# Dense stage: VectorE takes the next g before the low part of this one, sums its outputs bank by bank, and the token splits move

## The chip, the cores and the metric

The kernel runs on one core of a Trainium2 chip. The metric is the time of one execution on the device in microseconds (us), lower is better; a time is the median of several runs.

## The reference, cut to what matters

Attention, a layer of eight experts with one chosen for each token, and a dense layer are computed one after the other, in float32. The change is in the dense layer alone, whose tokens are the experts' outputs:

```python
def _moe2_ref(x, w_in, w_out):          # x (2304, 512), w_in (512, 2048), w_out (2048, 512)
    h = x @ w_in
    g = h - np.tanh(h)
    return (g @ w_out).astype(np.float32)
```

## The kernel before

`dense` works through the 2304 tokens in 9 groups (`GROUPS`) of 256 (two tiles of 128, `GT`), and in each group through 8 pairs (`KP`) of 128-wide slices of the 2048 hidden features. A pair is a **step**; `pair_of(step)` gives its group g and its place m in it, and there are 72. Each engine has its own program, written out in order, with semaphores between them.

Float32 products are made from two parts: a number is split into a high part (`fp32r`) and the low rest, and three matmuls (high x high, high x low, low x high) stand for one. ScalarE makes the high part, VectorE the low one by subtraction.

A step goes through these stages.

- `up(step)` on PE: h = y w_in for two slices, 24 matmuls, into one of three PSUM banks (`DEPTH`). PE runs it three steps ahead: in iteration s of PE's loop stand `up(s+3)`, then `down(s)`.
- `read_h` on ScalarE reads h four times (magnitude, tanh, a square, a relu); `bend_h` on VectorE makes tanh's polynomial from it (L1958, L1961, L1967). There is one buffer `mag`, so `read_h(s+1)` waits for `bend_h(s)`.
- `take_g` on VectorE (L1976): g = h - curve, into `g_raw`, which has two buffers (step % 2). It waits for `g_used`, which `down` of the step before last raises, since `g_lo` lies in the same memory as `g_raw`.
- `combine` on GpSimd (L1922 to L1927), from group 1 on: four sums and differences of g's quarters. From there on `down` is a Strassen-like product in 7 block products instead of 8 (`PRODUCTS`), which come out in four PSUM banks (`m_ps`). Group 0 uses plain products.
- `split_g` on ScalarE (L1837), the high part of the 7 operands; `split_lo` on VectorE (L1985), the low part.
- `down(step)` on PE: 21 matmuls into `m_ps`, summed over the 8 steps of a group.

At the end of a group ScalarE copies one product (`copy_m1`, group 0: `evac_first`), VectorE's `collect` adds the others in seven dependent additions into `o_sb` (the same memory as `y_sb`, so the trace writes `y_sb<-m_ps`), SyncE stores it. PE's `down` of the next group's first step waits for `post_step`, bank by bank (`BANK_FREE`).

The tokens of group g+1 are prepared while group g runs: GpSimd's `gather` fetches them by index once the output of the group before is stored (behind `combine` of place m = 2), ScalarE's `gate_y` scales them (m = 2), PE transposes them (`turn_y`, m = 3 and 4), ScalarE and VectorE split them (`split_y`, L1803 and L1992, m = 3 and 4), and PE's `up` of the next group, begun at m = 5, waits for `y_split`. In group 1 ScalarE and VectorE also split sums of w_out's blocks (`split_t`, L1854 and L2012).

Nothing but these programs' order and the semaphores sets what runs when: each engine takes its instructions in the order written, and a waiting one holds all behind it.

Of the kernel before, what the change touches and what calls it, by code (L numbers as in the profile page):

```python
# [11 lines left out]
ALU = mybir.AluOpType  # L12
# [8 lines left out]
D = H * DH  # L21
# [1557 lines left out]
            (S4, W22, 3, 0))  # L1579
PLAIN = ((G11, 0, 0, 0), (G21, 1, 0, 0), (G12, 0, 2, 2), (G22, 1, 2, 2))  # L1580
POSTS = 7
RING_Y = 6
BANK_FREE = (2, 3, 6, 7)


def dense(nc, w_out, id_sb, y_dram, w_hi, w_lo, w_at, free_at, pos_i, gate, out):
# [7 lines left out]
    with ExitStack() as ctx:  # L1594
        def sem(name):
            return ctx.enter_context(nc.semaphore(name))
# [54 lines left out]
        glo_done = sem("glo_done")  # L1651
        g_used = sem("g_used")
        m1_copied = sem("m1_copied")
        post_step = sem("post_step")
        o_stored = sem("o_stored")
        block = ctx.enter_context(nc.Block())
# [51 lines left out]
        def _(pe):  # L1708
# [44 lines left out]
            def down(step):  # L1753
                g, m = pair_of(step)
                r = step % 2

                pe.wait_ge(glo_done, step + 1)
                if g == 1:

                    pe.wait_ge(wo_split, KP + m + 1)  # L1760
                for a, w, bank, side in PRODUCTS:
                    if m == 0 and side == 0:
                        if g > 1:

                            pe.wait_ge(post_step, posts_of(g - 2) + BANK_FREE[bank])
                        elif bank < GT:

                            pe.wait_ge(first_out, bank + 1)
                    terms = ((g_hi[r][:, a - 1, :], wo_hi[m]), (g_hi[r][:, a - 1, :], wo_lo[m]), (g_lo[r][:, a, :], wo_hi[m]))
                    for h, (rows, cols) in enumerate(terms):  # L1770
                        op = nc.tensor.matmul(m_ps[:, bank, side, :], rows, cols[:, w, :],  # L1771
                                              start=m == 0 and side == 0 and h == 0, stop=m == KP - 1 and h == 2,
                                              skip_group_check=True)
                op.then_inc(g_used, 1)

            turn_y(0, 0)
# [15 lines left out]
        def _(act):  # L1792
# [69 lines left out]

            def copy_m1(g):

                act.wait_ge(g_used, (g + 1) * KP)
                if g == GROUPS - 1:

                    act.wait_ge(o_stored, 16 * g)
                nc.scalar.activation(o_sb[:, 1, 0:HALF_D], m_ps[:, 0, 0, :], ACT.Identity).then_inc(m1_copied, 1)

            act.wait_ge(bias_set, 1)
            for m in range(EARLY):
# [6 lines left out]
            split_g(0)  # L1879
            for step in range(LAST_PAIR):  # L1880
                g, m = pair_of(step)
                if m == 0 and g == 1:
                    evac_first()
                elif m == 0 and g > 1:
                    copy_m1(g - 1)
                if step + 2 < LAST_PAIR:
                    read_h(step + 2)
                if step + 1 < LAST_PAIR:
                    split_g(step + 1)
                if step + EARLY < KP:  # L1890
                    split_w(step + EARLY)
# [4 lines left out]
                if g + 1 < GROUPS:  # L1896
                    if m == 2:
                        gate_y(g + 1)
                    if m >= KP - DEPTH - 2 and m < KP - DEPTH:
                        split_y(g + 1, m - (KP - DEPTH - 2))  # L1900
            copy_m1(GROUPS - 1)

        @block.gpsimd
        def _(pool):
# [40 lines left out]
            for step in range(KP, LAST_PAIR):  # L1945
                g, m = pair_of(step)
                combine(step)
                if m == 2 and g + 1 < GROUPS:
                    gather(g + 1)

        @block.vector
        def _(dve):
# [59 lines left out]
                nc.vector.tensor_tensor(wo_lo[m][:, at, :], wo_raw[m][:, at, :], wo_hi[m][:, at, :].bitcast(F32),  # L2012
                                        ALU.subtract).then_inc(wo_split, 1)

            def collect(g):
                first = [o_sb[:, 1, 0:HALF_D], o_sb[:, 1, HALF_D:D], o_sb[:, 0, 0:HALF_D], o_sb[:, 0, HALF_D:D]]
                o11, o12, o21, o22 = first
                done = posts_of(g - 1)

                dve.wait_ge(m1_copied, g)  # L2020
                nc.vector.tensor_tensor(o12, m_ps[:, 1, 1, :], o11, ALU.add).then_inc(post_step, 1)
                dve.wait_ge(post_step, done + 1)
                nc.vector.tensor_tensor(o11, m_ps[:, 0, 1, :], o11, ALU.add).then_inc(post_step, 1)
                nc.vector.tensor_tensor(o22, m_ps[:, 1, 0, :], o12, ALU.add).then_inc(post_step, 1)
                dve.wait_ge(post_step, done + 3)
                nc.vector.tensor_tensor(o21, m_ps[:, 2, 0, :], o22, ALU.add).then_inc(post_step, 1)
                nc.vector.tensor_tensor(o12, m_ps[:, 2, 1, :], o12, ALU.add).then_inc(post_step, 1)
                dve.wait_ge(post_step, done + 4)
                nc.vector.tensor_tensor(o22, m_ps[:, 2, 1, :], o22, ALU.add).then_inc(post_step, 1)
                dve.wait_ge(post_step, done + 5)  # L2030
                nc.vector.tensor_tensor(o12, m_ps[:, 3, 0, :], o12, ALU.add).then_inc(post_step, 1)

            nc.vector.memset(bend_bias[:], BEND_BIAS)
            nc.vector.memset(end_bias[:], -TANH_END).then_inc(bias_set, 1)
# [8 lines left out]
            take_g(1)  # L2043
            for step in range(LAST_PAIR):
                g, m = pair_of(step)
                if m == 0 and g > 1:
                    collect(g - 1)
                if step + 2 < LAST_PAIR:
                    bend_h(step + 2)
                if step + 1 < LAST_PAIR:  # L2050
                    split_lo(step + 1)
                if step + EARLY < KP:
                    split_w(step + EARLY)
# [1 line left out]
                    split_t(step + EARLY - KP)  # L2055
                if g + 1 < GROUPS and m >= KP - DEPTH - 2 and m < KP - DEPTH:
                    split_y(g + 1, m - (KP - DEPTH - 2))
                if step + 2 < LAST_PAIR:
                    take_g(step + 2)
                if 0 < step <= KP:  # L2060
                    split_t1(step - 1)
            collect(GROUPS - 1)


def build(nc, a, out):
# [83 lines left out]
```

## Time and profile before

| | |
|---|---|
| time, median of 3 runs | 1059.85 us (1058.54 to 1060.08) |
| the profiled execution's own time | 1059.43 us |
| its span | 1057.6 us |
| granted TensorE clock, mean | 0.98 |
| busy: PE / VectorE / ScalarE / GpSimd | 976.7 / 644.9 / 585.8 / 603.4 us |
| PE's waits from 630 us on, for `y_lo` | 9.3 us |

The span runs from the first to the last instruction in the profile; the execution's own time is a little longer. The attention and the experts take the first 630 us or so, the dense stage the rest. Busy is the time in which an engine worked; a wait is named by the instruction that ended it (`PE hd_ps L1735 <- DVE y_lo L1992`: PE's matmuls into `hd_ps` waited for VectorE's write of `y_lo`). DVE is VectorE, ACT ScalarE, POOL GpSimd. Matmuls overlap: one takes 0.28 us in the rows, but one starts every 0.12 us.

### The profile page before, as it was taken

To read this page: it belongs to the slowest core of one execution; us is meant where nothing else is said; L and a number is where in the kernel's file an instruction comes from. 1 tells how busy PE (TensorE), PEld (TensorE's weight loads), DVE (VectorE), ACT (ScalarE), POOL (GpSimd) and SP (SyncE) were. 2 spreads that over 40 slices of the span, in tenths; PEclk is the share of its full clock that TensorE was granted. 3 is DMA by queue.
4 is the path that set the end of the run, shared out by engine and by line. 5 is a ranking of instruction groups with operands and counts; after the bars stand their busy time and mean duration, and the time that the engine had idled before them with its cause. 6 is when DMAs were issued, how large, how long until landed. Compare 5 with 4: busy or idle time off the path is not lost. (4 is left out here: it accounts for less than half of the span.)

```text
span 1057.6 us, 20502 instructions
## 1 busy us (share of the span) xinstructions
PE 976.7 (92%) x6840; PEld 902.4 (85%) x6841; DVE 644.9 (61%) x1120; ACT 585.8 (55%) x1148; POOL 603.4 (57%) x515
## 2 busy tenths in 40 slices
PE   3899999999998799999999949998999999999995
PEld 2889899899997678888888848898999999999994
DVE  5677777777776851111111127977877778778774
ACT  2677777777776642232222226876666566566652
POOL 1998878888720159579958038053435544454442
PEclk9899999999999899999999979999999999999998
DMA  8767565565742365324441041010100101001000
GB/s 248 193 190 201 172 168 161 170 185 161 255 122 72 134 236 179 120 82 147 142 120 60 23 148 71 1 41 1 42 21 20 41 2 40 21 22 35 7 22 20
DMA packets 55945, 108.32 MB, mean 102 GB/s; under 512 B 17984, under 2 KB 23616, under 8 KB 53568
## 3 DMA queue, kind: packets, MB, share of 16 engines
q1 hardware_dynamic: 49088, 89.93, 29.0%
q0 software_dynamic: 3440, 11.27, 3.3%
q10 hardware_dynamic: 3344, 6.13, 1.7%
q8 instruction: 48, 0.79, 0.3%
q14 instruction: 25, 0.20, 0.1%
HBM read 61.89 MB, written 17.03 MB: 75 GB/s over the span
## 5 line engine op out<-in xcount | busy, mean ns | idle before, releaser
L1735 PE MATMUL hd_ps<-y_hi,w_hi 128*128 128x256 f32 x576 | 163.0, 283 | 9.3 <-DVE y_lo L1992 9.3
L1922 POOL TENSOR_TENSOR g_raw<-g_raw 128x128 f32<-128x128 f32 x64 | 44.2, 691 | 212.9 <-DVE g_raw L1976 212.8
L1735 PE MATMUL hd_ps<-y_hi,w_lo 128*128 128x256 f32 x576 | 161.6, 281 | 0.0
L1735 PE MATMUL hd_ps<-y_lo,w_hi 128*128 128x256 f32 x576 | 161.5, 280 | 0.0
L1771 PE MATMUL m_ps<-wo_hi,g_hi 128*128 128x256 f32 x448 | 129.0, 288 | 6.2 <-DVE g_lo L1985 5.3
L1837 ACT ACTIVATE g_hi<-g_raw 128x896 fp32r<-128x896 f32 x64 | 61.0, 954 | 122.8 <-POOL g_raw L1927 122.8
L1771 PE MATMUL m_ps<-wo_hi,g_lo 128*128 128x256 f32 x448 | 126.9, 283 | 0.0
L1771 PE MATMUL m_ps<-wo_lo,g_hi 128*128 128x256 f32 x448 | 126.6, 282 | 0.0
L1040 DVE TENSOR_REDUCE neg_max<-ps 128x1 f32<-128x576 f32 x144 | 108.0, 750 | 29.6 <-PE ps L586 27.1
L1056 DVE TENSOR_TENSOR pt_lo<-ps,pt_hi 128x512 fp32r<-128x512 f32 x144 | 99.3, 690 | 42.8 <-ACT pt_hi L803 41.0
L803 ACT ACTIVATE pt_hi<-ps 128x512 fp32r<-128x512 f32 x144 | 87.0, 604 | 59.4 <-PE ps L633 58.0
L1735 PEld LDWEIGHTS hd_ps<-y_hi,w_hi 128*128 128x128 f32 x576 | 109.7, 190 | 11.8 <-DVE y_lo L1992 11.3
L1985 DVE TENSOR_TENSOR g_lo<-g_raw,g_hi 128x896 fp32r<-128x896 f32 (+1 forms) x72 | 76.7, 1066 | 58.1 <-ACT g_hi L1837 58.1
L1735 PEld LDWEIGHTS hd_ps<-y_lo,w_hi 128*128 128x128 f32 x576 | 109.7, 190 | 0.3
L1735 PEld LDWEIGHTS hd_ps<-y_hi,w_lo 128*128 128x128 f32 x576 | 109.7, 190 | 0.0
L782 ACT ACTIVATE probs<-ps,neg_max 128x576 f32<-128x576 f32 x128 | 95.6, 747 | 15.8 <-DVE neg_max L1040 15.5
L586 PE MATMUL ps<-k_st,q_st 128*128 128x288 f32 x512 | 94.5, 309 | 7.3 <-DMA q_st<-qk_split 4.9
L633 PE MATMUL ps<-id_sb,probs 128*128 128x128 f32 x576 | 87.4, 278 | 6.0 <-DVE pt_lo L1056 5.6
L1771 PEld LDWEIGHTS m_ps<-wo_hi,g_hi 128*128 128x128 f32 x448 | 85.8, 192 | 7.8 <-DVE g_lo L1985 5.9
L1499 DVE TENSOR_TENSOR h_lo<-ht_ps,h_hi 128x512 fp32r<-128x512 f32 x40 | 25.8, 686 | 103.4 <-ACT h_hi L1454 103.4
L657 PE MATMUL ps<-pt_hi,v_split 128*128 128x256 f32 (+1 forms) x320 | 85.7, 349 | 2.4 <-DVE pt_hi L1056 0.8
L1771 PEld LDWEIGHTS m_ps<-wo_hi,g_lo 128*128 128x128 f32 x448 | 85.6, 191 | 0.0
(262 smaller groups left out, 2663.5 us busy)
## 6 DMA issues: line engine op xcount, KB each, us to landing
k_st<-qk_split SPq DMA_DIRECT2D x64, 288.0 KB, 4.7
raw_qk<-in_qk SPq DMA_DIRECT2D x14, 1152.0 KB, 5.3
w_stage<-in_w SPq DMA_DIRECT2D x28, 512.0 KB, 3.7
q_st<-qk_split SPq DMA_DIRECT2D x60, 144.0 KB, 3.4
y_rows<-y_row ACTq DMA_DIRECT2D x20, 256.0 KB, 2.3
raw_v<-in_v SPq DMA_DIRECT2D x32, 128.0 KB, 2.3
w_stage<-in_w_in SPq DMA_DIRECT2D x8, 512.0 KB, 3.8
wo_raw<-in_w_out SPq DMA_DIRECT2D x8, 512.0 KB, 5.4
```

The costliest lines, as they stand in the source:

```text
L586: last = nc.tensor.matmul(dst[:, a:z], q_st[r][u][:, at:at + P], keys[r][u][:, key:key + z - a], start=h == 0, stop=h == 1)
L633: last = nc.tensor.transpose(dst[:, j * P:(j + 1) * P], probs[r][:, j, key:key + P], id_sb[:])
L657: nc.tensor.matmul(ps[:, CUT - MAIN // 2 - P + a:CUT - MAIN // 2 - P + z], main, pt_hi[:, k, a:z], start=begin, stop=False)
L782: nc.scalar.activation(dst, score[(r + i) % 2], ACT.Exp, bias=neg_max[r][:, i:i + 1], accum_out=row_sum[r][:, i:i + 1]).then_inc(exp_done, 1)
L803: op = nc.scalar.activation(pt_hi[:, FULL if name == "M" else int(name[1]), P:P + MAIN], src, ACT.Identity)
L1040: nc.vector.tensor_reduce(neg_max[r][:, i:i + 1], score[(r + i) % 2], AX.X, ALU.max, negate=True).then_inc(max_done, 1)
L1056: nc.vector.tensor_tensor(lo_at, src, hi_at.bitcast(F32), ALU.subtract).then_inc(lo_done, 1)
L1735: op = nc.tensor.matmul(hd_ps[step % DEPTH][:, k * G:(k + 1) * G], w[:, c, cols], y[r][:, c % 2, :], start=c == 0 and k == 0 and h == 0, s ...
L1771: op = nc.tensor.matmul(m_ps[:, bank, side, :], rows, cols[:, w, :], start=m == 0 and side == 0 and h == 0, stop=m == KP - 1 and h == 2, s ...
L1837: nc.scalar.activation(g_hi[r][:], g_raw[r][:, 1:8, :], ACT.Identity).then_inc(ghi_done, 1)
L1922: nc.gpsimd.tensor_tensor(g[:, S1, :], g[:, G21, :], g[:, G22, :], ALU.add).then_inc(sum_step, 1)
L1985: nc.vector.tensor_tensor(g_lo[r][:, at, :], g_raw[r][:, at, :], hi.bitcast(F32), ALU.subtract).then_inc(glo_done, 1)
```

## The change

Four things are changed in the dense stage; no instruction is added or removed.

- VectorE: from step 8 on, `take_g(s+2)` stands before `split_lo(s+1)`, not behind it; `split_y` and `split_t` now also stand before `split_lo`.
- ScalarE: from step 8 on, `split_g(s+1)` stands at the end of the iteration, behind `split_t`, `gate_y` and `split_y`.
- The output sums: PE raises a new semaphore `m_done` when each of the first three banks of `m_ps` is complete in a group's last step; ScalarE's copy waits for the first bank rather than for the whole step and goes to another half of `o_sb`; `collect` is cut in two. Three additions stand before `take_g` in the group's last iteration, four behind `split_lo`. The first bank is free after one addition instead of two (`BANK_FREE`).
- GpSimd: in group 1 the gather of group 2 stands behind `combine` of place 1, not 2.

```diff
--- before.py
+++ after.py
@@ -1579,8 +1579,8 @@
             (S4, W22, 3, 0))
 PLAIN = ((G11, 0, 0, 0), (G21, 1, 0, 0), (G12, 0, 2, 2), (G22, 1, 2, 2))
 POSTS = 7
-RING_Y = 6
-BANK_FREE = (2, 3, 6, 7)
+BANKS = 3
+BANK_FREE = (1, 3, 6, 7)
 
 
 def dense(nc, w_out, id_sb, y_dram, w_hi, w_lo, w_at, free_at, pos_i, gate, out):
@@ -1651,6 +1651,7 @@
         glo_done = sem("glo_done")
         g_used = sem("g_used")
         m1_copied = sem("m1_copied")
+        m_done = sem("m_done")
         post_step = sem("post_step")
         o_stored = sem("o_stored")
         block = ctx.enter_context(nc.Block())
@@ -1771,6 +1772,8 @@
                         op = nc.tensor.matmul(m_ps[:, bank, side, :], rows, cols[:, w, :],
                                               start=m == 0 and side == 0 and h == 0, stop=m == KP - 1 and h == 2,
                                               skip_group_check=True)
+                    if m == KP - 1 and side == 1:
+                        op.then_inc(m_done, 1)
                 op.then_inc(g_used, 1)
 
             turn_y(0, 0)
@@ -1862,11 +1865,11 @@
 
             def copy_m1(g):
 
-                act.wait_ge(g_used, (g + 1) * KP)
+                act.wait_ge(m_done, BANKS * (g - 1) + 1)
                 if g == GROUPS - 1:
 
                     act.wait_ge(o_stored, 16 * g)
-                nc.scalar.activation(o_sb[:, 1, 0:HALF_D], m_ps[:, 0, 0, :], ACT.Identity).then_inc(m1_copied, 1)
+                nc.scalar.activation(o_sb[:, 1, HALF_D:D], m_ps[:, 0, 0, :], ACT.Identity).then_inc(m1_copied, 1)
 
             act.wait_ge(bias_set, 1)
             for m in range(EARLY):
@@ -1879,13 +1882,9 @@
             split_g(0)
             for step in range(LAST_PAIR):
                 g, m = pair_of(step)
-                if m == 0 and g == 1:
-                    evac_first()
-                elif m == 0 and g > 1:
-                    copy_m1(g - 1)
                 if step + 2 < LAST_PAIR:
                     read_h(step + 2)
-                if step + 1 < LAST_PAIR:
+                if g == 0 and step + 1 < KP:
                     split_g(step + 1)
                 if step + EARLY < KP:
                     split_w(step + EARLY)
@@ -1898,7 +1897,13 @@
                         gate_y(g + 1)
                     if m >= KP - DEPTH - 2 and m < KP - DEPTH:
                         split_y(g + 1, m - (KP - DEPTH - 2))
-            copy_m1(GROUPS - 1)
+                if KP <= step + 1 < LAST_PAIR:
+                    split_g(step + 1)
+                if m == KP - 1:
+                    if g == 0:
+                        evac_first()
+                    else:
+                        copy_m1(g)
 
         @block.gpsimd
         def _(pool):
@@ -1945,7 +1950,7 @@
             for step in range(KP, LAST_PAIR):
                 g, m = pair_of(step)
                 combine(step)
-                if m == 2 and g + 1 < GROUPS:
+                if m == (1 if g == 1 else 2) and g + 1 < GROUPS:
                     gather(g + 1)
 
         @block.vector
@@ -2012,23 +2017,32 @@
                 nc.vector.tensor_tensor(wo_lo[m][:, at, :], wo_raw[m][:, at, :], wo_hi[m][:, at, :].bitcast(F32),
                                         ALU.subtract).then_inc(wo_split, 1)
 
-            def collect(g):
-                first = [o_sb[:, 1, 0:HALF_D], o_sb[:, 1, HALF_D:D], o_sb[:, 0, 0:HALF_D], o_sb[:, 0, HALF_D:D]]
-                o11, o12, o21, o22 = first
+            def collect(g, first):
+                o11, o12, o21, o22 = [o_sb[:, 1, 0:HALF_D], o_sb[:, 1, HALF_D:D], o_sb[:, 0, 0:HALF_D], o_sb[:, 0, HALF_D:D]]
                 done = posts_of(g - 1)
-
-                dve.wait_ge(m1_copied, g)
-                nc.vector.tensor_tensor(o12, m_ps[:, 1, 1, :], o11, ALU.add).then_inc(post_step, 1)
-                dve.wait_ge(post_step, done + 1)
-                nc.vector.tensor_tensor(o11, m_ps[:, 0, 1, :], o11, ALU.add).then_inc(post_step, 1)
-                nc.vector.tensor_tensor(o22, m_ps[:, 1, 0, :], o12, ALU.add).then_inc(post_step, 1)
-                dve.wait_ge(post_step, done + 3)
-                nc.vector.tensor_tensor(o21, m_ps[:, 2, 0, :], o22, ALU.add).then_inc(post_step, 1)
-                nc.vector.tensor_tensor(o12, m_ps[:, 2, 1, :], o12, ALU.add).then_inc(post_step, 1)
-                dve.wait_ge(post_step, done + 4)
-                nc.vector.tensor_tensor(o22, m_ps[:, 2, 1, :], o22, ALU.add).then_inc(post_step, 1)
-                dve.wait_ge(post_step, done + 5)
-                nc.vector.tensor_tensor(o12, m_ps[:, 3, 0, :], o12, ALU.add).then_inc(post_step, 1)
+                banks = BANKS * (g - 1)
+                if first:
+
+                    dve.wait_ge(m1_copied, g)
+                    nc.vector.tensor_tensor(o11, m_ps[:, 0, 1, :], o12, ALU.add).then_inc(post_step, 1)
+
+                    dve.wait_ge(m_done, banks + 2)
+                    dve.wait_ge(post_step, done + 1)
+                    nc.vector.tensor_tensor(o12, m_ps[:, 1, 1, :], o12, ALU.add).then_inc(post_step, 1)
+                    dve.wait_ge(post_step, done + 2)
+                    nc.vector.tensor_tensor(o22, m_ps[:, 1, 0, :], o12, ALU.add).then_inc(post_step, 1)
+                else:
+
+                    dve.wait_ge(m_done, banks + 3)
+                    dve.wait_ge(post_step, done + 3)
+                    nc.vector.tensor_tensor(o21, m_ps[:, 2, 0, :], o22, ALU.add).then_inc(post_step, 1)
+                    nc.vector.tensor_tensor(o12, m_ps[:, 2, 1, :], o12, ALU.add).then_inc(post_step, 1)
+                    dve.wait_ge(post_step, done + 4)
+                    nc.vector.tensor_tensor(o22, m_ps[:, 2, 1, :], o22, ALU.add).then_inc(post_step, 1)
+
+                    dve.wait_ge(g_used, (g + 1) * KP)
+                    dve.wait_ge(post_step, done + 5)
+                    nc.vector.tensor_tensor(o12, m_ps[:, 3, 0, :], o12, ALU.add).then_inc(post_step, 1)
 
             nc.vector.memset(bend_bias[:], BEND_BIAS)
             nc.vector.memset(end_bias[:], -TANH_END).then_inc(bias_set, 1)
@@ -2043,11 +2057,9 @@
             take_g(1)
             for step in range(LAST_PAIR):
                 g, m = pair_of(step)
-                if m == 0 and g > 1:
-                    collect(g - 1)
                 if step + 2 < LAST_PAIR:
                     bend_h(step + 2)
-                if step + 1 < LAST_PAIR:
+                if step + 1 < KP:
                     split_lo(step + 1)
                 if step + EARLY < KP:
                     split_w(step + EARLY)
@@ -2055,11 +2067,16 @@
                     split_t(step + EARLY - KP)
                 if g + 1 < GROUPS and m >= KP - DEPTH - 2 and m < KP - DEPTH:
                     split_y(g + 1, m - (KP - DEPTH - 2))
+                if m == KP - 1 and g > 0:
+                    collect(g, True)
                 if step + 2 < LAST_PAIR:
                     take_g(step + 2)
+                if KP <= step + 1 < LAST_PAIR:
+                    split_lo(step + 1)
+                if m == KP - 1 and g > 0:
+                    collect(g, False)
                 if 0 < step <= KP:
                     split_t1(step - 1)
-            collect(GROUPS - 1)
 
 
 def build(nc, a, out):
```

VectorE where groups 1 and 2 meet, before. `g_raw<-hd_ps,curve` is `take_g`, `g_lo<-g_raw,g_hi` is `split_lo`, `curve` is `bend_h`, `y_sb<-m_ps,y_sb` are the output sums; the number behind a name tells its two buffers apart.

```order
L1967 COPY_PREDICATED curve_10774<-mag,tanh 128x512
L1985 TENSOR_TENSOR g_lo_10782<-g_raw_10780,g_hi_10775 128x896
L1976 TENSOR_TENSOR g_raw_10781<-hd_ps,curve_10774 128x512
L2021 TENSOR_TENSOR y_sb<-m_ps,y_sb 128x256
L2023 TENSOR_TENSOR y_sb<-m_ps,y_sb 128x256
L2024 TENSOR_TENSOR y_sb<-m_ps,y_sb 128x256
L2026 TENSOR_TENSOR y_sb<-m_ps,y_sb 128x256
L2027 TENSOR_TENSOR y_sb<-m_ps,y_sb 128x256
L2029 TENSOR_TENSOR y_sb<-m_ps,y_sb 128x256
L2031 TENSOR_TENSOR y_sb<-m_ps,y_sb 128x256
L1958 SCALAR_TENSOR_TENSOR curve_10773<-curve_10773 128x512
```

The same place of the changed kernel:

```order
L1972 COPY_PREDICATED curve_10774<-mag,tanh 128x512
L2027 TENSOR_TENSOR y_sb<-m_ps,y_sb 128x256
L2031 TENSOR_TENSOR y_sb<-m_ps,y_sb 128x256
L2033 TENSOR_TENSOR y_sb<-m_ps,y_sb 128x256
L1981 TENSOR_TENSOR g_raw_10781<-hd_ps,curve_10774 128x512
L1990 TENSOR_TENSOR g_lo_10782<-g_raw_10780,g_hi_10775 128x896
L2038 TENSOR_TENSOR y_sb<-m_ps,y_sb 128x256
L2039 TENSOR_TENSOR y_sb<-m_ps,y_sb 128x256
L2041 TENSOR_TENSOR y_sb<-m_ps,y_sb 128x256
L2045 TENSOR_TENSOR y_sb<-m_ps,y_sb 128x256
L1963 SCALAR_TENSOR_TENSOR curve_10773<-curve_10773 128x512
```

`take_g` has moved ahead of `split_lo`, three of the seven sums ahead of both, and four stay behind.

ScalarE in group 2 at places m = 2 and 3, before. `y_sb<-y_sb,gate` is `gate_y`, `y_hi<-yt_ps` is `split_y`, `g_hi<-g_raw` is `split_g`, the others are `read_h`.

```order
L1821 ACTIVATE mag<-mag,end_bias 128x512
L1837 ACTIVATE g_hi_10776<-g_raw_10781 128x896
L1798 ACTIVATE y_sb<-y_sb,gate 128x512 x2
L1813 ACTIVATE mag<-hd_ps 128x512
L1814 ACTIVATE tanh<-hd_ps 128x512
L1820 ACTIVATE curve_10774<-mag,bend_bias 128x512
L1821 ACTIVATE mag<-mag,end_bias 128x512
L1837 ACTIVATE g_hi_10775<-g_raw_10780 128x896
L1803 ACTIVATE y_hi_10767<-yt_ps 128x512
```

The same place of the changed kernel:

```order
L1824 ACTIVATE mag<-mag,end_bias 128x512
L1801 ACTIVATE y_sb<-y_sb,gate 128x512 x2
L1840 ACTIVATE g_hi_10776<-g_raw_10781 128x896
L1816 ACTIVATE mag<-hd_ps 128x512
L1817 ACTIVATE tanh<-hd_ps 128x512
L1823 ACTIVATE curve_10774<-mag,bend_bias 128x512
L1824 ACTIVATE mag<-mag,end_bias 128x512
L1806 ACTIVATE y_hi_10767<-yt_ps 128x512
L1840 ACTIVATE g_hi_10775<-g_raw_10780 128x896
```

`gate_y` and `split_y` now stand ahead of the `split_g` that they stood behind.

## Rows read from the trace of the kernel before

**Rows 1.** The page, part 1: busy us (share of the span) and instructions.
```profile
PE 976.7 (92%) x6840; PEld 902.4 (85%) x6841; DVE 644.9 (61%) x1120; ACT 585.8 (55%) x1148; POOL 603.4 (57%) x515
```

**Rows 2.** PE's waits, 630 us to the end: total us, times, longest.
```profile
PE hd_ps L1735 <- DVE y_lo L1992: 9.3, 9, 2.3
PE m_ps L1771 <- DVE g_lo L1985: 5.3, 3, 2.6
...
PE m_ps L1771 <- DVE y_sb L2023: 0.7, 3, 0.3
```

**Rows 3.** Three single steps on PE: start:end, length, busy (matmuls), clock, DMA.
```profile
818.36:823.65 5.29, 5.29 (x47) 1.00 0.02 3
907.79:913.00 5.21, 5.21 (x47) 1.00 0.00 0
756.16:761.86 5.70, 5.70 (x51) 1.00 0.01 3
```

**Rows 4.** PE from 701 to 1029 us, eight stretches and sum, same columns.
```profile
701.46:720.44 18.98, 17.16 (x146) 1.00 0.09 28
720.44:767.57 47.13, 44.84 (x370) 0.96 0.07 24
...
991.04:1029.44 38.40, 37.42 (x317) 1.00 0.04 15
sum 327.98, PE 317.03; mean PE 39.63
```

**Rows 5.** Timeline of one undisturbed step: start, length, engine, line, operation.
```profile
819.60 0.69 DVE L1976 TENSOR_TENSOR g_raw<-hd_ps,curve 128x512 f32<-128x512 f32 x1
...
820.20 0.68 DVE L1958 SCALAR_TENSOR_TENSOR curve<-curve 128x512 f32<-128x512 f32 x1
...
820.37 0.84 POOL L1922 TENSOR_TENSOR g_raw<-g_raw 128x128 f32<-128x128 f32 x1 [2.80 <-DVE g_raw L1976]
...
821.74 0.93 DVE L1967 COPY_PREDICATED curve<-mag,tanh 128x512 f32<-128x512 uint32 x1
...
822.13 0.82 POOL L1927 TENSOR_TENSOR g_raw<-g_raw 128x128 f32<-128x128 f32 x1
...
822.98 0.95 ACT L1837 ACTIVATE g_hi<-g_raw 128x896 fp32r<-128x896 f32 x1 [2.23 <-POOL g_raw L1927]
...
823.84 0.58 ACT L1813 ACTIVATE mag<-hd_ps 128x512 f32<-128x512 f32 x1
...
823.97 1.09 DVE L1985 TENSOR_TENSOR g_lo<-g_raw,g_hi 128x896 fp32r<-128x896 f32 x1 [1.30 <-ACT g_hi L1837]
...
824.79 0.72 ACT L1820 ACTIVATE curve<-mag,bend_bias 128x512 f32<-128x512 f32 x1
```

**Rows 6.** Timeline, VectorE, then GpSimd, where steps 7 and 8 meet.
```profile
685.54 0.69 DVE L1976 TENSOR_TENSOR g_raw<-hd_ps,curve 128x512 f32<-128x512 f32 x1 [0.70 <-PE m_ps L1748]
...
686.48 0.95 DVE L1958 SCALAR_TENSOR_TENSOR curve<-curve 128x512 f32<-128x512 f32 x1
...
686.84 0.91 POOL L1923 TENSOR_TENSOR g_raw<-g_raw 128x128 f32<-128x128 f32 x1
```

**Rows 7.** GpSimd's second gather of a group, and the DMA view there (landing).
```profile
796.83 1.21 POOL L1914 DMA_INDIRECT y_sb<-y_rows,pos_i  x1 [0.30 <-issue]
...
y_sb<-y_rows,pos_i POOLq DMA_INDIRECT x2, 3.6
```

**Rows 8.** Timeline of VectorE in group 1, a split of w_out's sums.
```profile
715.81 0.94 DVE L2012 TENSOR_TENSOR wo_lo<-wo_raw,wo_hi 128x768 fp32r<-128x768 f32 x1
```

**Rows 9.** Timeline of the tail: PE's last matmul, the copy, first and last sum.
```profile
1049.64 0.28 PE L1771 MATMUL m_ps<-wo_hi,g_lo 128*128 128x256 f32 x1
...
1049.96 0.38 ACT L1869 ACTIVATE y_sb<-m_ps 128x256 f32<-128x256 f32 x1 [3.98 <-PE m_ps L1771]
...
1050.37 0.42 DVE L2021 TENSOR_TENSOR y_sb<-m_ps,y_sb 128x256 f32<-128x256 f32 x1 [3.27 <-ACT y_sb L1869]
...
1052.62 0.41 DVE L2031 TENSOR_TENSOR y_sb<-m_ps,y_sb 128x256 f32<-128x256 f32 x1
```

## The prediction

> **What bounds the kernel now.** I read the page first: PE is busy 92% of the span [rows 1], so only its gaps are to be won. The change touches the dense stage alone, from 630 us on, so I read PE's waits there. The largest, 9.3 us in nine waits, is for `y_lo`, the low part of the next group's turned tokens; 5.3 us in three is for `g_lo`, 0.7 us in three for the output sums [rows 2]. All three are made by VectorE, which is only 61% busy [rows 1]. So PE waits for the place of things in VectorE's row, not for its work.
>
> Then I cut PE's time into stretches. A step (24 `up` matmuls, 21 `down` matmuls) takes 5.29 us undisturbed, 5.21 in two of the eight groups; one with a transposition of the next group's tokens in it takes 5.70, so a transposition costs 0.42 [rows 3]. From 701.46 to 1029.44 us there are 58 steps, 16 of them in the quicker groups, and 14 transpositions: 42 x 5.29 + 16 x 5.21 + 14 x 0.42 = 311.4 us. The stretches sum to 327.98 [rows 4]: **16.6 us of stall**. The first two stretches hold 18.98 - 16.7 = 2.3 and 47.13 - 43.2 = 3.9 (in the second the granted clock is 0.96 of full speed [rows 4]: about 0.08 x 47 = 3.8 us at the lower of the two levels, 1.2 GHz, which costs 1.9 us of work; PE's longest wait of 2.3 us [rows 2] lies in this stretch). That is 6.2 for group 1; the other 10.4 fall on six group ends, 1.7 each.
>
> The undisturbed step shows why [rows 5]. `take_g` (L1976) at 819.60; GpSimd's four sums from 820.37 to 822.95; ScalarE's `split_g` (L1837) at 822.98; VectorE's `split_lo` (L1985) at 823.97, 1.3 us idle before it; only then the next `take_g`, 1.0 later. The ring is 5.37 us, more than PE's 5.29, and VectorE holds nothing but 4.1 us of work in it. PE lives on its lead, which each group end (sums, transpositions) uses up.
>
> **The change part by part.** I write E for the time at which PE ends `down(s)`.
>
> *`take_g(s+2)` ahead of `split_lo(s+1)`.* The ring opens: GpSimd's sums of step s+2 start a step earlier than they are needed, and the wait of 1.3 us before `split_lo` goes. But `take_g(s+2)` writes the buffer that `down(s)` reads, so it waits for E (that wait is seen at 685.54, which PE released [rows 6]; I take 0.1 us). `split_lo(s+1)` is now queued behind it: E + 0.1 + 0.6 + 1.1 + 0.1 = E + 1.9. PE wants it after the next `up`, 24/45 of 5.29 = 2.8 us, started 0.15 before E: E + 2.65. So there is 0.75 us to spare in each step.
>
> *The price is GpSimd's.* Its first sum now starts 0.77 behind `take_g`'s start, with `split_lo` running since 0.6. Such meetings are in the trace: the first sum takes 0.84 beside L1958, the last 0.82 beside L1967 [rows 5], and L1923 takes 0.91 behind a 0.95 us L1958 [rows 6], where the two sums between 821.21 and 822.13 take 0.46 each [rows 5]; each waits for the other's end and finishes some 0.3 behind it. So from `take_g` to the end of the sums, now 3.35 (819.60 to 822.95), I bound 3.4 (the first sum alone held up, ending at 0.6 + 1.1 + 0.3 = 2.0 rather than 1.6, the last one then free) and 4.3 (two later sums held up as well, by 0.5 and 0.4). I take 3.9. VectorE loses 0.15 to 0.4 per meeting. The ring over two steps is then 3.9 + `split_g` 0.9 + `read_h` to its square 1.7 (823.84 to 825.51) + bend 2.5 (820.20 to 822.67) + 0.6 = 9.6 us [rows 5], 10.0 with the upper bound, under PE's 10.6. PE sets the pace, with little to spare.
>
> The Trainium skill ("SBUF — State Buffer", section on the two separate sides) says that a VectorE instruction with two SBUF inputs and a GpSimd one that reads SBUF exclude each other for their whole length, and that a GpSimd-queued gather can be starved in the same way. By that rule both `split_lo` and the bend's first and last instruction lock the sums out, which speaks against this change: with every meeting of that kind the time would be the one of rival 2 below, rather than the forecast. The durations above agree with the lock.
>
> *The group's end.* ScalarE's copy of the first product stays behind `split_g(8g+8)`. Let b be the end of `down(8g+7)`. `take_g(8g+8)` starts at b - 5.3 + 0.1, its sums end at b - 1.3, `split_g` at b - 0.4, the copy at b. The first three output sums now stand ahead of `take_g(8g+9)`, at (1052.62 - 1050.37)/6 = 0.38 each [rows 9]: `take_g` at b + 1.2, `split_lo(8g+8)` from b + 1.8, seen at b + 3.0, against b + 2.65. PE stalls 0.35 (0 at the lower bound of the sums, 0.8 at the upper). The four other sums (1.5 us) and the bend (2.5) then push `take_g(8g+10)` to b + 6.9, where PE releases at b + 0.35 + 5.3 + 0.1: 1.1 late, of which 0.75 is to spare, so another 0.3 (0 to 0.5).
>
> *Gathers and the gate.* ScalarE's `gate_y` now stands ahead of `split_g(8g+11)`. The gather is issued behind GpSimd's sums of step 8g+10: these end at b + 6.9 + 3.9 = b + 10.8, the second gather starts about 1.2 + 2 x 0.3 later and lands 3.6 after that [rows 7]: b + 16.2. Gate 1.3 (two activations of L1820's size), `split_g` 0.9, `split_lo` 1.2: b + 19.6, against b + 0.35 + 0.3 + 3 x 5.29 + 2.65 = b + 19.2. Stall 0.4 (0 to 0.9). The tokens' splits now stand ahead of `split_g`/`take_g`, so they end before PE asks: the `y_lo` waits go. Sum per group end: **1.05 (0 to 2.2)** in place of 1.7; six of them: 10.4 becomes 6.3, **-4.1 (-10.4 to +2.8)**.
>
> *Group 1.* VectorE also splits w_out's sums, 0.94 [rows 8], about 0.87 start to start, with two SBUF inputs: 4.1 + 0.87 = 5.0 us of work a step, plus 0.3 to 0.6 of meetings: 5.3 to 5.6 against PE's 5.29. Six such steps at 0.2, two of them with 0.6 for `y_lo`, leave about 3.0 of the 6.2 us (0.5 to 5). **-3.2 (-5.7 to -1.2)**. The gather moved one step earlier has its tokens before the gate.
>
> *The tail.* The last `up` starts at 1029.44 [rows 4]; + 2.8 + 2.5 = 1034.7 ends `down(68)`, and `down(71)` ends at 1049.8 [rows 9]: 15.1 us for three `down`s of 2.5, since each waits for the whole ring (5.3 us in three waits [rows 2]). Now: `split_lo(69)` at +1.9, `down(69)` to 4.4, `take_g(71)` 4.7, `split_lo(70)` 5.5 to 6.6, `down(70)` to 9.1; sums of step 71 end at 4.7 + 3.5, `split_g` 9.1, `split_lo(71)` 10.3, `down(71)` to 12.9: -2.2. The first three output sums and the copy lie beside `down(71)`; the last four end 1.5 behind it, where seven and the copy took 1053.03 - 1049.92 = 3.1 [rows 9]: -1.6. **-3.8 (-5 to -2)**.
>
> The extra increments, the gathers' place and the other half of `o_sb` for the copy cost nothing I can see: they add no instruction to any engine; without that cover the earlier gather of group 2 would hold GpSimd's sums of step 10 by 1 us.
>
> **Sum.** -4.1 - 3.2 - 3.8 = -11.1. The profiled execution took 1059.4 us (span 1057.6 and 1.8 around it), 0.4 under the median 1059.85. 1059.4 - 11.1 = **1048.3 us**. All bounds good: -21.1, 1038.3; all bad: -0.4, 1059.0.
>
> **Rivals.**
> 1. *PE never waits after group 1.* GpSimd's sums stay near 3.4: group ends and gate cost nothing. For it: VectorE has 61% of work. Against: only by a hair, and it needs every meeting to fall well. 1059.4 - 10.4 - 4.5 - 4.5 = 1040.0. Chance 0.22.
> 2. *The sums' meetings take the place of the ring.* Sums 4.3, each group end stalls 1.8, group 1 keeps 5: 1059.4 + 1.0 - 1.2 - 3.0 = 1056.2. For it: a sum of 0.91 us behind a VectorE instruction occurs already [rows 6]; against it: a bend often starts late enough to let the sums pass. Chance 0.18, with what lies between it and the forecast (1052.5 to 1057.3).
> 3. *No change within 0.2%* (2.1 us, about what a measurement of this kernel can tell from none): what the middle wins, group 1 loses, about 1058.5. Chance 0.05.
> 4. *Slower: `split_lo` behind PE's release.* Place: each of 60 steps, `split_lo(s+1)` behind a `take_g(s+2)` that cannot start before E. Where `split_lo` comes x us later than E + 1.9, PE stalls x - 0.75 in each step. The point from which it decides: 60 (x - 0.75) > 16.6 + 3.8, x > 1.1 us. At x = 1.4: 1059.4 - 20.4 + 39 = 1078. For it: L1958 already grows to 0.95 when GpSimd has come first [rows 6], and the bend is ahead in the queue. Against: the two-step ring of 10.0 leaves 0.6. Chance 0.07.
>
> The forecast (its own range 1043 to 1052.5) has 0.48. It holds the time with rivals 1 and most of 2 between 1038.5 and 1055, leaving out 0.2. Faster by over 0.2%: 0.22 + 0.48 + 0.18 = 0.88; within: 0.05; slower 0.07.
>
> **What the profile after would show.** Right: no PE wait for `y_lo` in groups 2 to 8; the idle time before `split_lo` now ends with nothing or is gone, and `take_g`'s idle time is ended by PE; the steady step 5.29 on all engines; at each group end one PE wait for `g_lo` under 1 us and one two steps later behind the gate; GpSimd's first sum near 1.2 us; `down(71)` ends 12.9 us behind `down(68)`; no drop of the clock in group 1. Wrong: waits for `g_lo` in steady steps (rival 4), sums that end 4.3 behind `take_g` throughout (rival 2), group ends without any wait (rival 1).

## The result, and the profile after

| | before | changed |
|---|---|---|
| median | 1059.96 us (1058.54 to 1061.18) | **1046.31 us** (1045.82 to 1048.25) |
| profiled execution, span | 1059.43, 1057.6 | 1046.65, 1044.6 |

Ratio 0.9875, 95% interval 0.9857 to 0.9893: faster by 13.7 us. The forecast was 1048.3 (1038.5 to 1055).

The page, part 1, of the changed kernel, against [rows 1]:

```profile
PE 974.9 (93%) x6840; PEld 900.4 (86%) x6841; DVE 661.6 (63%) x1120; ACT 586.1 (56%) x1148; POOL 639.1 (61%) x515
```

The instructions are the same in number, yet VectorE is busy 16.7 us longer and GpSimd 35.7: the price of their meetings. PE's waits from 630 us on, against [rows 2] (total us, times, longest). The first, at the dense stage's very start, is no loss of the change: in the kernel before it takes 11.2 us too, and ends at 629.4, just outside [rows 2].

```profile
PE yt_ps L1719 <- ACT y_sb L1801: 11.3, 1, 11.3
PE m_ps L1772 <- DVE g_lo L1990: 6.2, 11, 1.9
...
PE hd_ps L1736 <- DVE y_lo L1997: 1.1, 2, 0.6
```

Of the 9.3 us for `y_lo` 1.1 are left, both waits ahead of 680 us and none in groups 2 to 8. What is left is for `g_lo`. A row of waits undercounts, since a matmul is shown as 0.28 us where one starts each 0.12; so stalls are taken from lengths. PE of the changed kernel, single steps, then the same 11 and 47 steps as in [rows 4] (start:end, length, busy, clock, DMA):

```profile
707.16:712.89 5.73, 5.73 (x51) 1.00 0.01 3
767.73:772.95 5.22, 5.22 (x48) 1.00 0.01 3
778.17:783.98 5.81, 5.57 (x48) 1.00 0.08 33
783.98:789.26 5.28, 5.28 (x48) 1.00 0.17 66
794.47:800.40 5.93, 5.92 (x52) 1.00 0.00 0
811.34:816.63 5.29, 5.29 (x47) 1.00 0.01 3
```

```profile
701.74:762.52 60.78, 60.56 (x514) 1.00 0.06 19
762.52:1019.63 257.11, 254.77 (x2157) 1.00 0.07 24
```

The 58 steps take 317.89 us instead of 327.98 [rows 4], for the same 311.4 us of work: 6.5 us of stall for 16.6. Of the work 11 x 5.29 + 4 x 0.42 = 59.9 us lie in the first stretch, 251.5 in the second, so group 1 (with its own end and the step behind it) keeps 0.9 us of 6.2, and the six later group ends 5.6 of 10.4. The granted clock is 1.00 in both stretches (0.96 before where group 1 waited [rows 4]).

The undisturbed step and the group's end behind it, timeline of the changed kernel (start, length, engine, line, operation, [idle before <- what ended it]); it answers to [rows 5]:

```profile
773.21 0.69 DVE L1981 TENSOR_TENSOR g_raw<-hd_ps,curve 128x512 f32<-128x512 f32 x1 [0.76 <-PE m_ps L1772]
773.82 1.08 DVE L1990 TENSOR_TENSOR g_lo<-g_raw,g_hi 128x896 fp32r<-128x896 f32 x1
773.99 1.24 POOL L1927 TENSOR_TENSOR g_raw<-g_raw 128x128 f32<-128x128 f32 x1 [2.15 <-DVE g_raw L1981]
774.82 0.95 DVE L1963 SCALAR_TENSOR_TENSOR curve<-curve 128x512 f32<-128x512 f32 x1
775.18 0.91 POOL L1928 TENSOR_TENSOR g_raw<-g_raw 128x128 f32<-128x128 f32 x1
775.80 0.69 DVE L1966 SCALAR_TENSOR_TENSOR curve<-curve,hd_ps 128x512 f32<-128x512 f32 x1
776.05 0.46 POOL L1930 TENSOR_TENSOR g_raw<-g_raw 128x128 f32<-128x128 f32 x1
776.59 0.46 POOL L1932 TENSOR_TENSOR g_raw<-g_raw 128x128 f32<-128x128 f32 x1
777.08 0.95 ACT L1840 ACTIVATE g_hi<-g_raw 128x896 fp32r<-128x896 f32 x1 [2.06 <-POOL g_raw L1932]
777.94 0.37 ACT L1872 ACTIVATE y_sb<-m_ps 128x256 f32<-128x256 f32 x1
778.34 0.42 DVE L2027 TENSOR_TENSOR y_sb<-m_ps,y_sb 128x256 f32<-128x256 f32 x1 [0.59 <-ACT y_sb L1872]
778.87 0.42 DVE L2031 TENSOR_TENSOR y_sb<-m_ps,y_sb 128x256 f32<-128x256 f32 x1
...
779.67 0.68 DVE L1981 TENSOR_TENSOR g_raw<-hd_ps,curve 128x512 f32<-128x512 f32 x1
780.26 1.08 DVE L1990 TENSOR_TENSOR g_lo<-g_raw,g_hi 128x896 fp32r<-128x896 f32 x1
781.40 0.39 PE L1772 MATMUL m_ps<-wo_hi,g_hi 128*128 128x256 f32 x1 [0.24 <-DVE g_lo L1990]
```

`take_g`'s idle time is ended by PE, as foreseen; `split_lo` waits for nothing. The first sum is held up until `split_lo` ends, the second until L1963 ends. The sums end at 777.05, 3.84 behind `take_g` (forecast 3.9). At the group's end the first addition waits for ScalarE's copy, which stands behind `split_g`; `take_g` comes at 779.67 and PE waits for the `split_lo` behind it.

### The profile page after: what moved, and what is told of

Its sections match the earlier page's. It is cut to its first block and busy times, and to the rows that moved or that the text cites. A ratio compares the mean times of both kernels' runs of the same rounds, so it can differ in the third digit from the quotient of the medians.

```text
span 1044.6 us, 20526 instructions
## 1 busy us (share of the span) xinstructions
PE 974.9 (93%) x6840; PEld 900.4 (86%) x6841; DVE 661.6 (63%) x1120; ACT 586.1 (56%) x1148; POOL 639.1 (61%) x515
## 5 line engine op out<-in xcount | busy, mean ns | idle before, releaser
L1927 POOL TENSOR_TENSOR g_raw<-g_raw 128x128 f32<-128x128 f32 x64 | 70.1, 1095 | 164.3 <-DVE g_raw L1981 164.2
L1499 DVE TENSOR_TENSOR h_lo<-ht_ps,h_hi 128x512 fp32r<-128x512 f32 x40 | 25.8, 686 | 101.8 <-ACT h_hi L1454 101.8
L1772 PEld LDWEIGHTS m_ps<-wo_lo,g_hi 128*128 128x128 f32 x448 | 84.9, 189 | 0.0
```

The source lines that it names most:

```text
L1499: nc.vector.tensor_tensor(h_lo[:, cols, :], ht_ps[f][:], h_hi[:, cols, :].bitcast(F32), ALU.subtract).then_inc(h_split, 1)
L1927: nc.gpsimd.tensor_tensor(g[:, S1, :], g[:, G21, :], g[:, G22, :], ALU.add).then_inc(sum_step, 1)
```

## The experiments

Each kernel is compared with the kernel before, run beside it; the kernel before took 1059.96 to 1060.3 us in these comparisons. "11 steps" and "47 steps" are the lengths of PE's two stretches above (work alone: 59.9 and 251.5 us), "rest" runs from there to the span's end, "start" is where the first begins; all three of the profiled execution.

| kernel | median us | ratio (95%) | start | 11 steps | 47 steps | rest |
|---|---|---|---|---|---|---|
| before | 1059.96 | 1 | 701.5 | 66.1 | 261.9 | 28.2 |
| changed | 1046.31 | 0.9875 (0.9857-0.9893) | 701.7 | 60.8 | 257.1 | 25.0 |
| e1_vector_only | 1056.55 | 0.9953 (0.9936-0.9970) | 704.7 | 66.8 | 256.4 | 28.6 |
| e10_sums_split_ahead | 1049.55 | 0.9897 (0.9880-0.9913) | 702.4 | 61.4 | 256.1 | 27.9 |
| e2_tokens_only | 1059.64 | 0.9993 (0.9983-1.0002) | 703.3 | 62.5 | 263.5 | 28.1 |
| e3_sums_only | 1059.29 | 0.9994 (0.9981-1.0008) | 702.3 | 66.1 | 262.2 | 27.3 |
| e4_sums_undone | 1048.31 | 0.9886 (0.9867-0.9905) | 701.5 | 60.8 | 257.5 | 26.4 |
| e5_gather_back | 1048.04 | 0.9882 (0.9861-0.9902) | 700.7 | 62.0 | 257.6 | 26.6 |
| e6_copy_first | 1043.94 | 0.9841 (0.9824-0.9857) | 701.6 | 60.3 | 253.2 | 27.0 |
| e7_gate_behind | 1046.58 | 0.9871 (0.9854-0.9887) | 701.6 | 61.2 | 255.2 | 26.6 |
| **e8_both** | **1041.43** | 0.9820 (0.9804-0.9837) | 701.4 | 60.7 | 251.9 | 25.8 |
| e9_fifth_sum | 1057.65 | 0.9975 (0.9961-0.9988) | 702.3 | 62.7 | 264.5 | 25.4 |

**The theory**: the ring `take_g`, sums, `split_g`, `split_lo` set the pace, and VectorE's order opens it. **The rivals**: the gain comes from the tokens' splits or the output sums.

### VectorE's order alone (e1_vector_only)

```diff
-                if step + 1 < LAST_PAIR:
+                if step + 1 < KP:
                     split_lo(step + 1)
...
                     take_g(step + 2)
+                if KP <= step + 1 < LAST_PAIR:
+                    split_lo(step + 1)
```

> The kernel before with VectorE's order alone changed (next g, then the low part). Ring theory (the gain comes from opening the ring take_g, GpSimd's sums, split_g, split_lo, take_g): nearly the whole gain is here, and since the output sums stay whole behind split_lo, and the gate stays behind split_g, the stalls of 0.4 at the group ends and of 0.2 to 0.7 at the gate, which the changed kernel has, are missing: about 1044 us (1042 to 1047). Token theory (the gain is the 8 us of waits for y_lo, won by the new place of the token splits on ScalarE): 1055 or more. Sums theory (the gain is the collection bank by bank): 1058 or more.

The interval makes it 3 to 7 us faster, not 13 to 18, and this expectation failed. The 47 steps gain 5.5 us, and the stalls at the gate are gone, as foreseen; those at the group ends are not, and 4.9 us of stall are left. But group 1 loses: 0.7 in the 11 steps, and the step ahead of them, from 697.96, takes 6.75. The waits of VectorE from 690 to 740 us name it, and the timeline shows the way round:

```profile
DVE wo_lo L2012 <- ACT wo_hi L1854: 8.3, 7, 1.4
```

```profile
713.49 0.68 DVE L1976 TENSOR_TENSOR g_raw<-hd_ps,curve 128x512 f32<-128x512 f32 x1
...
717.42 0.95 ACT L1837 ACTIVATE g_hi<-g_raw 128x896 fp32r<-128x896 f32 x1 [1.43 <-POOL g_raw L1927]
718.28 0.83 ACT L1854 ACTIVATE wo_hi<-wo_raw 128x768 fp32r<-128x768 f32 x1
...
719.14 0.96 DVE L2012 TENSOR_TENSOR wo_lo<-wo_raw,wo_hi 128x768 fp32r<-128x768 f32 x1 [1.13 <-ACT wo_hi L1854]
720.02 0.68 DVE L1992 TENSOR_TENSOR y_lo<-yt_ps,y_hi 128x512 fp32r<-128x512 f32 x1
720.62 0.68 DVE L1976 TENSOR_TENSOR g_raw<-hd_ps,curve 128x512 f32<-128x512 f32 x1
```

VectorE's `split_t` is now ahead of `take_g`, ScalarE's is still behind `split_g`, which waits for the sums of the last `take_g`. That closes a new ring: `take_g` to `split_g` 3.9, from there to ScalarE's `split_t` 0.86, to VectorE's 0.86, and back to `take_g` 0.88: 6.5 us, 7.1 with the tokens' split. PE's steps there take 6.5 to 7.1 us.

### The same, and ScalarE's split_t ahead of split_g (e10_sums_split_ahead)

```diff
-                if step + 1 < LAST_PAIR:
+                if g == 0 and step + 1 < KP:
                     split_g(step + 1)
...
                     split_t(step + EARLY - KP)
+                if KP <= step + 1 < LAST_PAIR:
+                    split_g(step + 1)
                 if g + 1 < GROUPS:
```

> VectorE's new order alone (the first experiment) and, on ScalarE, only the split of w_out's sums moved ahead of split_g; token splits, gate, gather and output sums as before. The first experiment kept group 1 slow because VectorE's split of w_out's sums, now ahead of take_g, waits for ScalarE's, which stands behind split_g: a ring again. If that is the missing piece, group 1 falls from 48 to 41 us and the rest stays as there: 1048 to 1050. If the token splits' place is needed as well: 1054 or more.

Measured 1049.55: this one place is worth 7.0 us. The 11 steps fall to 61.4, and VectorE's wait for `wo_hi` is gone. It still has `gate_y` and the tokens' splits behind `split_g`, and the old gather. e4 below has the same output sums and these three moved as well: 1048.31, 1.2 us less, with intervals that overlap. So these places matter little once `take_g` is early.

### ScalarE's order and the splits alone (e2_tokens_only)

```diff
-                if step + 1 < LAST_PAIR:
+                if g == 0 and step + 1 < KP:
                     split_g(step + 1)
...
                         split_y(g + 1, m - (KP - DEPTH - 2))
+                if KP <= step + 1 < LAST_PAIR:
+                    split_g(step + 1)
...
-                if step + 1 < LAST_PAIR:
+                if step + 1 < KP:
                     split_lo(step + 1)
...
+                if KP <= step + 1 < LAST_PAIR:
+                    split_lo(step + 1)
                 if step + 2 < LAST_PAIR:
                     take_g(step + 2)
```

> The kernel before with the token splits, and the splits of w_out's sums, ahead of split_g on ScalarE and ahead of split_lo on VectorE, but take_g still behind split_lo. Ring theory: the ring of 5.37 us stays and goes on to use up PE's lead; the waits for y_lo turn into waits for g_lo: 1057 to 1062 us. Token theory: 8 us of waits go, about 1051.

No difference that can be measured. Group 1 gains 3.6 us, but the 47 steps lose 1.6. The ring is untouched (`split_lo` at 772.50, 777.87, 783.24, each 5.37 behind the last), and the waits moved. PE's waits from 680 us on:

```profile
PE m_ps L1771 <- DVE y_sb L2025: 8.8, 7, 1.4
PE m_ps L1771 <- DVE g_lo L1987: 5.3, 5, 2.3
PE hd_ps L1735 <- DVE y_lo L1994: 0.5, 1, 0.5
```

The waits for `y_lo` are cured, but they were the symptom: PE now waits at each group's end for the output sums, which stand behind the late `split_lo`.

### The output sums alone, and everything but them (e3_sums_only, e4_sums_undone)

e3 is the changed kernel with the orders and the gather's place of before; e4 is the kernel before with both new orders and the gather's new place, its copy and `collect` untouched:

```diff
 e4, beside e1's two edits, on ScalarE and GpSimd:
-                if step + 1 < LAST_PAIR:
+                if g == 0 and step + 1 < KP:
                     split_g(step + 1)
...
                         split_y(g + 1, m - (KP - DEPTH - 2))
+                if KP <= step + 1 < LAST_PAIR:
+                    split_g(step + 1)
...
-                if m == 2 and g + 1 < GROUPS:
+                if m == (1 if g == 1 else 2) and g + 1 < GROUPS:
```

> The changed kernel with the orders of before and the output sums bank by bank. Ring theory: only the tail gains, 1.6 us, and the group ends 0.3 each at most: 1056 to 1059. Sums theory: 1050 or less.

> The changed kernel's orders, with the output sums of before (all seven behind split_lo at the start of the next iteration). Ring theory: the tail gives back 1.6 us, the group ends win about 0.4 each in seven places since split_lo no longer stands behind three sums: 1044 to 1047, so the new sums are worth about nothing on balance. Sums theory: 1054 or more.

e3 moves nothing that can be measured: the rival of the sums falls. e4 is 12.0 us faster than the kernel before (1060.30 beside it), of the 13.7; at 1048.31 it is above the 1044 to 1047 expected. Its 11 and 47 steps take 60.8 and 257.5 us, like the changed kernel's, so its group ends win nothing. They stall by another way: with all seven sums behind `split_lo`, PE waits for a bank at 781.23, and for the next `g_lo` one step later (0.18 us at 786.86):

```profile
781.23 0.36 PE L1771 MATMUL m_ps<-wo_hi,g_hi 128*128 128x256 f32 x1 [0.26 <-DVE y_sb L2025]
```

What the new sums add is at the very end: seven additions and the copy end 3.1 us behind e4's last matmul, 1.6 in the changed kernel.

### The gather of group 2 back (e5_gather_back)

```diff
-                if m == (1 if g == 1 else 2) and g + 1 < GROUPS:
+                if m == 2 and g + 1 < GROUPS:
```

> The changed kernel with the gather of group 2 behind the sums of place 2 again, as in all other groups. If the gather's earlier place matters, group 1 stalls at the gate by about 1 us more and later steps of it follow, 1047 to 1048 us; if the landing is hidden anyway, 1046.3 as before.

The intervals of e5 and the changed kernel overlap, so its 1048.04 settles nothing. The profile shows 1.2 us more in the 11 steps, of which one takes 6.64 us: the gate waits for the landing, which it does not in the changed kernel, holds `split_g` behind it until 707.83, and PE waits for that `g_lo`.

### The chain at a group's end (e9, e6, e7, e8)

e9 writes one operand once more, a fifth sum ahead of the third: pure work added, no value changed.

```diff
+                nc.gpsimd.tensor_tensor(g[:, S4, :], g[:, G12, :], g[:, G11, :], ALU.subtract).then_inc(sum_step, 1)
                 pool.wait_ge(sum_step, done + 1)
```

> The changed kernel with a fifth sum on GpSimd in each step (S4's slot is written once more before its final value, which changes no result): 0.42 us more between take_g and split_g. Chain theory (the residual stalls at group ends, at the gate and in the tail follow the end of GpSimd's sums, the steady steps do not): 0.4 us more in seven group ends, in six gates, some in the step behind a group's end, 0.4 to 0.8 in the tail: 6 to 8 us more than the changed kernel, 1052 to 1054 us, and steady steps stay at 5.29. If GpSimd has slack throughout: 1046 to 1047. If the ring over two steps is at its limit already, steady steps stretch by 0.1 or more: 1056 or more.

11.3 us, more than expected. Undisturbed steps stay at PE's 5.21 and 5.29, so the sums don't set the pace; of 10.2 us in the spans 1.9 fall on group 1's steps and 7.4 on the 47: 4.2 on the first step of a group, 1.1 on the second and 2.0 on the one with the gate. VectorE's `take_g` and last bend instruction in e9, and GpSimd's last two sums:

```profile
775.66 0.69 DVE L1982 TENSOR_TENSOR g_raw<-hd_ps,curve 128x512 f32<-128x512 f32 x1 [0.34 <-PE m_ps L1772]
...
779.43 0.77 DVE L1973 COPY_PREDICATED curve<-mag,tanh 128x512 f32<-128x512 uint32 x1
```

```profile
778.91 0.46 POOL L1931 TENSOR_TENSOR g_raw<-g_raw 128x128 f32<-128x128 f32 x1
779.45 1.02 POOL L1933 TENSOR_TENSOR g_raw<-g_raw 128x128 f32<-128x128 f32 x1
```

The fifth sum pushes the last into a third meeting, with the COPY_PREDICATED: the sums end 4.81 behind `take_g`, 0.97 later than before, not the 0.42 of one sum. This goes beyond rival 2 in the prediction (sums 4.3). Its 1057.65 lies near that rival's 1056.2, but in other parts: a group end stalls 2.15 us here ((264.46 - 251.5)/6; there 1.8), and group 1 keeps 2.8 (there 5).

e6 puts the copy ahead of `split_g` in a group's last iteration, e7 puts `gate_y` behind `split_g`, e8 does both:

```diff
-                    if m == 2:
-                        gate_y(g + 1)
...
+                if m == KP - 1 and g > 0:
+                    copy_m1(g)
                 if KP <= step + 1 < LAST_PAIR:
                     split_g(step + 1)
-                if m == KP - 1:
-                    if g == 0:
-                        evac_first()
-                    else:
-                        copy_m1(g)
+                if g + 1 < GROUPS and m == 2:
+                    gate_y(g + 1)
+                if m == KP - 1 and g == 0:
+                    evac_first()
```

> The changed kernel with ScalarE's copy of the first product ahead of split_g of the next group's first step, not behind it. If the stall at a group's end is the copy's wait behind split_g, which waits for GpSimd's sums (as the prediction has it), the stall of about 0.45 us goes in seven places: 3 us less than the changed kernel, about 1043 us. If it is the three additions in front of take_g themselves, it stays: 1046.

> The changed kernel with gate_y behind split_g again. If the stall of 0.2 to 0.7 us two steps into each group is split_g held up by the gate, which waits for the gather's landing, it goes in six or seven places: 2 us less, about 1044. If it is GpSimd's late sums, held up by the gathers' issue, it stays: 1046.

> Both of the above. If they are separate stalls they add: 5 us less than the changed kernel, about 1041.5. If each only hands PE's wait on to the next: 1043 to 1045.

e6: 3.9 us less in the 47 steps, and the time falls by 2.4. The first addition no longer waits for the copy, and `take_g` comes 0.8 us behind the end of the group's last `down` (778.28 and 777.50), not 1.5. That addition:

```profile
776.97 0.41 DVE L2026 TENSOR_TENSOR y_sb<-m_ps,y_sb 128x256 f32<-128x256 f32 x1
```

e7: 1.9 us less in the 47 steps, but its median is that of the changed kernel, where 2 us less were expected; in the profiled execution its tail is 1.6 us longer, with the same code in it. e8 is the fastest, 1041.43 us (1040.77 to 1041.67), faster than either kernel. Its two stretches, and PE's only waits from 680 us on, all three in the tail:

```profile
701.41:762.10 60.69, 60.62 (x514) 1.00 0.06 19
762.10:1013.97 251.87, 251.87 (x2157) 1.00 0.07 24
```

```profile
PE m_ps L1772 <- DVE g_lo L1989: 4.8, 3, 1.9
```

251.87 against 251.5 of work alone: from group 2 on PE sets the pace until the tail. In group 1 0.8 us of stall are left.

## Why the prediction was right, and where it missed

**The ring.** Right: e1's 47 steps gain 5.5 us from VectorE's order alone, and e2, which leaves the ring, gains nothing. `split_lo` ends as worked out: 773.82 + 1.08 = 774.90, or E + 1.95, where E = 772.95 is the end of PE's `down` (forecast E + 1.9), and PE starts `down` at 775.68 without a wait.

**The meetings.** 3.84 us for the sums against 3.9 taken. Two of them meet VectorE, at 1.24 and 0.91, for 0.46 alone; the first ends 0.33 behind `split_lo`. The third takes 0.46 beside L1966, which reads one of its inputs from PSUM, and the fourth 0.46 in a gap: two meetings for four sums. The Trainium skill ("SBUF — State Buffer", section "SBUF: two separate sides") says that the two engines' shared port is locked for a whole instruction; the trace agrees with it in these two sums. The gathers, which the prediction names beside it, show less: the second one's issue takes 1.54 us beside `split_lo`, 1.21 in the kernel before [rows 7], and no run here shows why.

**The group's end** (b is the end of the `down` of a group's last step). Forecast 0.35 + 0.3 + 0.4 = 1.05, measured 5.6/6 = 0.93, in other parts. The first step's 5.81 is 0.60 over 5.21 (0.45 to 0.8 at the other ends), so 0.35 was too small: the three additions were priced at 0.38 each from the tail's mean, but the first starts only at b + 0.17, behind the copy, and the second 0.53 later; `take_g` came at b + 1.5 (b = 778.17), not b + 1.2. The second, 0.3, was hardly there: 5.28 against 5.21. The gate's is 5.93 - 5.63 = 0.30 (0.2 to 0.7 in the other groups, mean 0.4): right, by the way foreseen, but the prediction counted it six times, and the last of the six group ends has no gate behind it, since no group follows. These rows of the changed kernel show the second gather, the gate behind its landing and `split_g` behind the gate:

```profile
790.49 1.54 POOL L1919 DMA_INDIRECT y_sb<-y_rows,pos_i  x1 [0.30 <-issue]
```

```profile
794.40 1.34 ACT L1801 ACTIVATE y_sb<-y_sb,gate 128x512 f32<-128x512 f32 x2 [2.45 <-DMA y_sb<-y_rows,pos_i]
795.64 0.94 ACT L1840 ACTIVATE g_hi<-g_raw 128x896 fp32r<-128x896 f32 x1
```

The gate starts at b + 16.2, the number of the prediction. e7 confirms it (-1.9 us for the five gates in the 47 steps), e6 the copy (-3.9).

**Group 1: the step that failed.** "Six such steps at 0.2, two of them with 0.6 for `y_lo`, leave about 3.0 of the 6.2 us": 0.9 are left, so this term was -5.3 instead of -3.2. The terms that it names add up to 6 x 0.2 + 2 x 0.6 = 2.4, not 3.0, and two of the six steps end before 701.46 us, where the stretch that the 6.2 was read from begins. Two things were left out besides. VectorE's excess was laid on PE at once, though the prediction itself had found 0.75 us to spare in each step; and where VectorE splits tokens (0.6), PE transposes (0.42), so its own step is 5.73 there. VectorE's `take_g` came every 5.2 to 5.8 us, as foreseen, and PE, at 5.3 to 5.7, hardly noticed. That gain hangs on ScalarE's `split_t` standing ahead of `split_g`: e1 and e10 show it, and the prediction didn't name it. It wrote of the tokens' splits, and counted `split_t` as VectorE's work only. It also passed over two of PE's waits before, the first of them for ScalarE's `gate_y`, so that not all of PE's waits were for VectorE:

```profile
PE yt_ps L1718 <- ACT y_sb L1798: 1.0, 1, 1.0
PE yt_ps L1718 <- DVE y_lo L1992: 0.8, 1, 0.8
```

Both are in group 1 (710.77 and 717.50). With the wait of 2.3 us for `y_lo` and the 1.9 us at the lower clock they make 6.0 of its 6.2 us.

**The tail.** The last `up` to the last matmul took 20.48 us and takes 18.75; the last sums end 1.6 behind it instead of 3.1, as forecast. PE in the tail of the changed kernel and of e6, and the end of the changed kernel:

```profile
1019.63:1038.38 18.75, 15.05 (x110) 0.91 0.00 0
```

```profile
1015.07:1035.87 20.80, 17.09 (x110) 0.75 0.00 1
```

```profile
1038.10 0.28 PE L1772 MATMUL m_ps<-wo_hi,g_lo 128*128 128x256 f32 x1
...
1039.58 0.41 DVE L2045 TENSOR_TENSOR y_sb<-m_ps,y_sb 128x256 f32<-128x256 f32 x1
```

Two waits of 2.0 us are left (1.85 in the rows), and behind the second the granted clock is at its lower level for some of the matmuls: from 1032.7 to 1035.9 most start 0.21 us apart instead of 0.12. The forecast took full speed: `down(68)` to the last matmul 12.9 us, measured 13.5 (1024.93 to 1038.38). e6 has the same tail, but more of it at the lower level (mean 0.75 instead of 0.91): 2 us longer. Over five kernels with this tail's code (the changed one, e5, e6, e7, e8) the rest is 25.0 to 27.0 us, so the -3.2 of the changed kernel's profile (28.2 to 25.0, forecast -3.8) is the good end of a gain of 1.2 to 3.2.

**The sum.** +0.3 at the start, -5.3, -4.8, -3.2 and +0.2 outside the span: -12.8 in the profiled executions, against -11.1 forecast. Nearly all of the difference is group 1 (-2.1) and the middle (-0.7), with the tail and small terms (+1.1) against them. Rival 1 (never a wait behind group 1, 1040.0) is what e8 comes near with two more moves (1041.43); rival 4 (stalls in steady steps) shows in no kernel behind group 1. Rival 2's own sum is off: six group ends at 1.8 are 10.8, 0.4 over the 10.4 of before, not 1.0, which makes 1055.6.

Open: why the dense stage's first matmul comes at 628.7 to 631.4 us in the twelve profiles, behind attention and experts whose code is the same (that is nearly all of e2's 1.9 us at "start"); what sets the clock's place in the tail; and whether e5's 1.7 us in the median are real.

## What to carry to other kernels

When two engines prepare the high and low parts of several things in turn, move an item ahead on both or on neither: moved on one alone, `split_t` made a ring of 6.5 us out of nothing. Look for the ring behind a wait before curing the wait itself: the waits for `y_lo` went away in e2, and the time stayed. Behind that, at a stage's end, each instruction in front of the one that releases the pace engine (a copy of 0.4, a gate of 1.3) can be moved by itself; here two such moves, with no instruction changed, gave 4.9 us more.

## What the runs showed of the hardware

A GpSimd sum of 128x128, 0.46 us alone, can be held up by several VectorE instructions in a row. In group 1 of the changed kernel:

```profile
698.02 1.08 DVE L1990 TENSOR_TENSOR g_lo<-g_raw,g_hi 128x896 fp32r<-128x896 f32 x1
699.02 0.42 DVE L2010 TENSOR_TENSOR wo_lo<-t_raw,wo_hi 128x256 fp32r<-128x256 f32 x1
699.36 0.69 DVE L1963 SCALAR_TENSOR_TENSOR curve<-curve 128x512 f32<-128x512 f32 x1
```

```profile
698.35 2.02 POOL L1927 TENSOR_TENSOR g_raw<-g_raw 128x128 f32<-128x128 f32 x1
```

It ends 0.3 us behind the third. In the steady step it ended 0.33 us behind the first, and VectorE's next, L1963, took 0.95 instead of 0.69. What decides between the two, no run here shows. And with the same two waits of 2.0 us in the tail, the granted clock is lower behind the second in the changed kernel (mean 0.91 over 18.75 us), and behind both in e6 (0.75 over 20.80): that moves the end by 2 us.
